# MLP matmuls of 512 tokens in one PSUM bank, with the rest tokens of all batches gathered

**Profile.** One profiled execution on the slowest core, in us unless ns is written; L12 is line 12 of the kernel. 1 busy time (PEld: TensorE's weight loads), 2 busy tenths in 40 slices (PEclk: granted clock), 3 DMA queues, 4 the chain that ended last, 5 costly groups with the idle time before them and its releaser, 6 DMA issues.

```text
span 876.4 us, 17517 instructions
## 1 busy us (share of the span) xinstructions
PE 860.5 (98%) x6368; PEld 824.8 (94%) x6368; DVE 437.5 (50%) x816; ACT 343.7 (39%) x857; POOL 481.8 (55%) x384
## 2 busy tenths in 40 slices
PE   7999999999999999999999999999999999999998
PEld 3565999999999999999999999999999999999998
DVE  1667457556552257555664156645555155423440
ACT  3774344435542235344553235444553233101221
POOL 4655456666674357666665355666665355533540
PEclk9999999999999999999999999999999999999999
DMA  9762634444434243444444234444442422323201
GB/s 262 199 191 88 192 98 125 123 125 125 124 98 137 65 105 88 125 119 122 121 123 122 92 85 124 123 124 124 120 118 88 124 83 85 98 71 85 73 1 55
DMA packets 56911, 99.68 MB, mean 114 GB/s; under 512 B 6656, under 2 KB 16896, under 8 KB 56832
## 3 DMA queue, kind: packets, MB, share of 16 engines
q1 hardware_dynamic: 54528, 93.87, 37.5%
q10 hardware_dynamic: 2304, 4.72, 1.5%
HBM read 91.75 MB, written 6.82 MB: 112 GB/s over the span
## 4 chain that ended last, share of the span: by engine, by line
PE 89%; DMA 3%; POOL 3%; SPq 2%; ACT 2%; issue 1%; DVE 0%; POOLq 0%; ACTq 0%
PE unit_ps L774 76%; PE unit_ps L735 5%; PE o_ps L722 3%; DMA qk_raw<-attn_qk 3%; PE turn_ps L709 2%; PE score_ps L701 2%; PE score_ps L700 2%; POOL k_lo L383 1%; POOL w_lo L366 1%; POOL qk_hi L377 1%; ACT qk_hi L555 1%; SPq L269 1%; SPq L288 0%; ACT tmp L555 0%; SPq L279 0%
## 5 line engine op out<-in xcount | busy, mean ns | idle before, releaser
L366 POOL TENSOR_TENSOR w_lo<-w_raw,w_hi 128x512 fp32r<-128x512 f32 x224 | 325.1, 1461 | 238.5 <-DVE w_hi L435 232.0
L774 PE MATMUL unit_ps<-x_hi,w_hi 128*128 128x288 f32 x1024 | 221.8, 298 | 3.4 <-ACT tmp L555 3.4
L774 PE MATMUL unit_ps<-x_hi,w_lo 128*128 128x288 f32 x1024 | 220.0, 297 | 0.0
L774 PE MATMUL unit_ps<-x_lo,w_hi 128*128 128x288 f32 x1024 | 219.6, 296 | 0.0
L774 PEld LDWEIGHTS unit_ps<-x_hi,w_hi 128*128 128x128 f32 x1024 | 164.9, 190 | 4.3 <-issue 4.3
L774 PE MATMUL unit_ps<-g_hi,w_hi 128*128 128x288 f32 x768 | 165.8, 297 | 0.0
L774 PEld LDWEIGHTS unit_ps<-x_hi,w_lo 128*128 128x128 f32 x1024 | 165.5, 189 | 0.0
L774 PEld LDWEIGHTS unit_ps<-x_lo,w_hi 128*128 128x128 f32 x1024 | 165.4, 189 | 0.0
L774 PE MATMUL unit_ps<-g_hi,w_lo 128*128 128x288 f32 x768 | 164.4, 296 | 0.0
L774 PE MATMUL unit_ps<-g_lo,w_hi 128*128 128x288 f32 x768 | 164.4, 296 | 0.0
L383 POOL TENSOR_TENSOR k_lo<-qk_raw,qk_hi 128x448 fp32r<-128x448 f32 x48 | 65.4, 1362 | 121.1 <-ACT qk_hi L555 121.1
(11 more groups left out here) (48 smaller groups left out, 874.8 us busy)
## 6 DMA issues: line engine op xcount, KB each, us to landing
w_raw<-w SPq DMA_DIRECT2D x80, 256.0 KB, 3.0
qk_raw<-attn_qk SPq DMA_DIRECT2D x96, 208.0 KB, 3.8
w_raw<-w_in SPq DMA_DIRECT2D x64, 256.0 KB, 2.7
w_raw<-w_out SPq DMA_DIRECT2D x64, 256.0 KB, 2.6
w_raw<-w_c SPq DMA_DIRECT2D x32, 256.0 KB, 2.8
v_raw<-attn_v SPq DMA_DIRECT2D x48, 128.0 KB, 3.6
out_t<-tmp ACTq DMA_DIRECT2D x16, 288.0 KB, 2.2
m_raw<-w_last SPq DMA_DIRECT2D x8, 256.0 KB, 5.7
```

The lines of the kernel that those rows point to most:

```text
L366: pool.tensor_tensor(w_lo[:, slot, :], w_raw[:, raw_slot, :], w_hi[:, slot, :].bitcast(F32), ALU.subtract).then_inc(w_lo_made, 1)
L774: last = pe.matmul(unit_ps[u % 2][:, half, 0:HALF], w[:, s % RING, cols], m[:, k0 + k, half * HALF:(half + 1) * HALF], start=first and k = ...
```

**Old kernel.**

| quantity | value |
|---|---|
| median of 3 runs | 878.71 us (878.12 to 879.59) |
| profiled execution | 878.26 us, span 876.4 us |
| granted TensorE clock, mean | 0.998 of full speed |
| PE busy | 860.5 us, 98%, 6,368 matmuls |
| DVE, ACT, POOL busy | 50%, 39%, 55% |
| MLP matmuls (L774) | 5,376 of 288 columns, mean 296 to 298 ns of one |
| idle before MLP matmuls | 3.4 us |

**Reference program.**

```python
def _attn_ref(q, k, v):                      # q, k, v: (4, 8, 576, 64)
    B, H, S, D = q.shape
    window, dilation = 32, 4
    scores = (1.0 / np.sqrt(D)) * np.matmul(q, k.transpose(0, 1, 3, 2))
    pos = np.arange(S)
    rel = pos[:, None] - pos[None, :]
    mask_plain = (rel >= 0) & (rel < window)
    mask_dil = (rel >= 0) & (rel < window * dilation) & (rel % dilation == 0)
    masks = np.stack([mask_plain if h < H // 2 else mask_dil for h in range(H)], axis=0)
    scores = np.where(masks[None, :, :, :], scores, -1000000000.0)
    attn = np.exp(scores - np.max(scores, axis=-1, keepdims=True))
    attn = attn / (np.sum(attn, axis=-1, keepdims=True) + 1e-09)
    return np.matmul(attn, v)

def reference(...):
    x = attn_out.transpose(0, 2, 1, 3).reshape(2304, 512)
    h = x @ moe_w_in                          # 512 x 2048
    x = np.maximum(0.01 * h, h) @ moe_w_out   # 2048 x 512
    a, b = x @ moe2_w1, x @ moe2_w2           # 512 x 1024 each
    return ((a * b) @ moe2_w3) @ moe2_w_out   # 1024 x 1024, 1024 x 512
```

**Patch.** A batch's MLP takes the first 128 tokens of each of its four runs, 512 columns in one matmul and one PSUM bank; there are four such banks instead of two pairs. The last 16 tokens of each run (64 a batch) are copied by ScalarE to rest_hi and rest_lo, and in the last batch each block does a second set of 12 matmuls of 256 columns (4 batches x 64) with the weights then in the ring, into the four banks that the attention used. These have their own evacuation, splits and stores. The loops over the batches are written out on all engines.

```diff
-HALF = S // 2
+MAIN_RUN = P
+MAIN = DILATION * MAIN_RUN
+REST_RUN = RUN - MAIN_RUN
+REST = B * DILATION * REST_RUN
...
+REST_X_AT = {6 + SLOTS * b: [b] for b in range(B - 1)}
+REST_X_AT[SLOTS * (B - 1) - 2] = [B - 1]
...
-        g_hi = sb("g_hi", [P, HF, S], F32R)
-        g_lo = sb("g_lo", [P, HF, S], F32R)
+        g_hi = sb("g_hi", [P, HF, MAIN], F32R)
+        g_lo = sb("g_lo", [P, HF, MAIN], F32R)
...
-        x1_hi = sb("x1_hi", [P, KD, S], F32R)
-        x1_lo = sb("x1_lo", [P, KD, S], F32R)
-        tmp = sb("tmp", [P, TMP, S], F32)
-
+        x1_hi = sb("x1_hi", [P, KD, MAIN], F32R)
+        x1_lo = sb("x1_lo", [P, KD, MAIN], F32R)
+        tmp = sb("tmp", [P, TMP, MAIN], F32)
+
+        rest_hi = sb("rest_hi", [P, KD, REST], F32R)
+        rest_lo = sb("rest_lo", [P, KD, REST], F32R)
+        rest_tmp = sb("rest_tmp", [P, TMP, REST], F32)
...
-        unit_ps = [psum("unit_ps0", [P, 2, 512]), psum("unit_ps1", [P, 2, 512])]
+        unit_ps = [psum(f"unit_ps{i}", [P, 512]) for i in range(BANKS)]
         score_ps = [psum("score_ps0", [P, 512]), psum("score_ps1", [P, 512])]
         turn_ps = psum("turn_ps", [P, 512])
         o_ps = psum("o_ps", [P, 512])
+        rest_ps = [*score_ps, turn_ps, o_ps]
...
+        def wait_rest_copied(eng, u):
+
+            stage, i = UNITS[u]
+            eng.wait_ge({"h": rest_g_made, "x1": rest_x1_lo_made, "a": rest_a_copied, "b": rest_c_made}[stage], i + 1)
...
             def leaky(b, f):
                 u = f
                 dve.wait_ge(h_scaled, of(HF, b, f))
-                t = tmp[:, f % TMP, :].rearrange("p (h n) -> p h n", h=2)
-                dve.tensor_tensor(t, unit_ps[u % 2][:, :, 0:HALF], t, ALU.max).then_inc(g_made, 1)
+                t = tmp[:, f % TMP, :]
+                dve.tensor_tensor(t, unit_ps[u % BANKS][:], t, ALU.max).then_inc(g_made, 1)
+
+            def rest_leaky(f):
+                u = f
+                dve.wait_ge(rest_scaled, f + 1)
+                t = rest_tmp[:, f % TMP, :]
+                dve.tensor_tensor(t, rest_ps[u % BANKS][:, 0:REST], t, ALU.max).then_inc(rest_g_made, 1)
...
+            def copy_rest_x(b):
+
+                act.wait_ge(x_lo_made, groups(b, GROUPS - 1))
+                per = REST // B
+                for x, rest in ((x_hi, rest_hi), (x_lo, rest_lo)):
+                    copy(rest[:, :, per * b:per * b + per].rearrange("p k (r n) -> p k r n", r=DILATION),
+                         x.bitcast(F32).rearrange("p k (r n) -> p k r n", r=DILATION)[:, :, :, MAIN_RUN:]).then_inc(
+                             rest_x_made, 1)
...
             def evacuate(b, stage, i):
 
                 u = UNITS.index((stage, i))
-                ps = unit_ps[u % 2][:, :, 0:HALF]
+                ps = unit_ps[u % BANKS][:]
                 if stage == "b":
                     return
-                act.wait_ge(block_used, blocks(b, last_slot[u]))
-                t = halves(tmp[:, i % TMP, :])
+                if b < B - 1:
+                    act.wait_ge(block_used, blocks(b, LAST_SLOT[u]))
+                else:
+                    act.wait_ge(main_done, u + 1)
+                t = tmp[:, i % TMP, :]
...
+            def rest_evacuate(stage, i):
+
+                u = UNITS.index((stage, i))
+                ps = rest_ps[u % BANKS][:, 0:REST]
+                if stage == "b":
+                    return
+                act.wait_ge(block_used, blocks(B - 1, LAST_SLOT[u]))
+                t = rest_tmp[:, i % TMP, :]
+                if stage == "h":
+                    if i >= TMP:
+                        act.wait_ge(rest_g_lo_made, i - TMP + 1)
+                    act.activation(t, ps, ACT.Copy, scale=0.01).then_inc(rest_scaled, 1)
+                if stage == "x1":
+                    copy(rest_hi[:, i, :], ps).then_inc(rest_x1_hi_made, 1)
...
+                if stage == "y":
+                    act.wait_ge(rest_c_lo_made, CF - TMP + i + 1)
+                    copy(t.rearrange("p (b n r) -> p b r n", b=B, r=DILATION),
+                         ps.rearrange("p (b r n) -> p b r n", b=B, r=DILATION)).then_inc(rest_copied, 1)
+                    act.wait_ge(rest_copied, i + 1)
+                    act.dma_start(out[i].rearrange("p (b s) -> p b s", b=B)[:, :, MAIN:],
+                                  t.rearrange("p (b s) -> p b s", b=B)).then_inc(rest_stored, 16)
...
+            for n in range(B * SLOTS + 2):
+                b, stage, i = ended_at(n - 1) or (None, None, None)
+                b2, stage2, i2 = ended_at(n - 2) or (None, None, None)
+                if stage:
+                    evacuate(b, stage, i)
+                    if b == B - 1:
+                        rest_evacuate(stage, i)
+                for group in groups_at(1, n):
+                    high_pt(*group)
+                for group in groups_at(2, n):
+                    high_x(*group)
+                if stage2 == "h":
+                    high_g(b2, i2)
+                    if b2 == B - 1:
+                        rest_high_g(i2)
...
+                for rest_b in REST_X_AT.get(n, ()):
+                    copy_rest_x(rest_b)
...
+            def main_part(x, k):
+                return x[:, k, :].rearrange("p (r n) -> p r n", r=DILATION)[:, :, 0:MAIN_RUN]
...
                 if first:
-                    if u >= 2:
-                        wait_unit_copied(pe, b, u - 2)
+                    if u >= BANKS:
+                        wait_unit_copied(pe, b, u - BANKS)
                     else:
-                        pe.wait_ge(out_copied, y_copies(b, u - 2))
+                        pe.wait_ge(out_copied, y_copies(b, u - BANKS))
...
                     for n, (w, m) in enumerate(terms):
-                        for half in range(2):
-                            last = pe.matmul(unit_ps[u % 2][:, half, 0:HALF], w[:, s % RING, cols],
-                                             m[:, k0 + k, half * HALF:(half + 1) * HALF],
-                                             start=first and k == 0 and n == 0, stop=final and k == 3 and n == 2)
+                        last = pe.matmul(unit_ps[u % BANKS][:], w[:, s % RING, cols],
+                                         main_part(m, k) if stage == "h" else m[:, k0 + k, :],
+                                         start=first and k == 0 and n == 0, stop=final and k == 3 and n == 2)
+                if b < B - 1:
+                    last.then_inc(block_used, 1)
+                    return
+                if final:
+                    last.then_inc(main_done, 1)
+                if first and u >= BANKS:
+                    wait_rest_copied(pe, u - BANKS)
+                if s == 0:
+                    pe.wait_ge(rest_x_made, 2 * B)
+                hi, lo = (rest_hi, rest_lo) if stage in ("h", "a", "b") else (rest_g_hi, rest_g_lo)
+                for k in range(4):
+                    if stage == "x1" and i == 0:
+                        pe.wait_ge(rest_g_lo_made, k0 + k + 1)
+                    if s == SLOT_AB:
+                        pe.wait_ge(rest_x1_lo_made, k + 1)
+                    if stage == "y" and i == 0:
+                        pe.wait_ge(rest_c_lo_made, k0 + k + 1)
+                    cols = slice(k * P, (k + 1) * P)
+                    terms = [(w_hi, hi), (w_hi, lo), (w_lo, hi)]
+                    for n, (w, m) in enumerate(terms):
+                        last = pe.matmul(rest_ps[u % BANKS][:, 0:REST], w[:, s % RING, cols], m[:, k0 + k, :],
+                                         start=first and k == 0 and n == 0, stop=final and k == 3 and n == 2)
                 last.then_inc(block_used, 1)
...
-            def batch(b, last):
-                for s in range(SLOTS):
-                    for g in [] if last else groups_at(2, s):
-                        values(b + 1, g)
-                    for g in [] if last else groups_at(1, s):
-                        turn(b + 1, g)
-                    for g in [] if last else groups_at(0, s):
-                        scores(b + 1, g)
-                    mlp_block(b, s)
-
-            with pe.Fori(0, B - 1) as b:
-                batch(b, False)
-            batch(B - 1, True)
+            for n in range(B * SLOTS):
+                for group in groups_at(2, n):
+                    values(*group)
+                for group in groups_at(1, n):
+                    turn(*group)
+                for group in groups_at(0, n):
+                    scores(*group)
+                mlp_block(n // SLOTS, n % SLOTS)
```

More of the change, by code:

```diff
@@ L72, in unit_ending @@
     return ("y", (s - SLOT_Y) // 2) if s % 2 == 1 else None
+UNIT_OF, LAST_SLOT = [], {}
+for s in range(SLOTS):
+    UNIT_OF.append(len(LAST_SLOT))
+    if unit_ending(s):
+        LAST_SLOT[len(LAST_SLOT)] = s
 MASKS = "ZCGZGG"
@@ L81 @@
 UNITS = [unit_ending(s) for s in range(SLOTS) if unit_ending(s)]
-assert len(UNITS) % 2 == 0 and SLOTS % RING == 0 and PRE_BLOCKS % RING == 0
+BANKS = 4
+assert len(UNITS) % BANKS == 0 and SLOTS % RING == 0 and PRE_BLOCKS % RING == 0
 def batch_schedule(g):
```

(214 more changed lines are left out.)

16 lines of the change are left out of this document (8 added, 8 removed).

**After the run.** Slower: a run takes 0.66% more time than it did.

| | before | changed |
|---|---|---|
| median (6 runs each) | 878.41 us | 883.99 us |
| range | 876.34 to 879.59 | 881.45 to 886.28 |
| ratio of the times | | 1.0066 (95% interval 1.0043 to 1.0089) |
| profiled execution, its span | 878.26, 876.4 us | 885.93, 883.9 us |
| PE busy | 860.5 us, 98% | 855.5 us, 97% |

The forecast was 841 us, clearly faster. The kernel is 0.7% slower. The two profiled spans lie 7.5 us apart, the medians 5.6 us. The first view is the page of the changed kernel: busy time and count by engine, the clock in slices, and the chain that ended last, by engine and by line. (PE is TensorE and PEld its weight loads, DVE is VectorE, ACT ScalarE, POOL GpSimd, SPq the queue that issues the loads. L890 are the changed kernel's MLP matmuls, L913 those of the rest tokens.)

The account below looks back on a forecast made before the run. TensorE, 98% busy, was taken to bound the kernel. The MLP sum falls 42 us, from 715 to 673, with 4 us allowed for new waits and at most half a microsecond gained at the end: 841 us, range 830 to 856.

Parts of the forecast that it names:

- the sum of the MLP: MLP matmuls on TensorE, start to start: 591 + 82 = 673 us, against 715 before, 42 us less.
- What bounds the kernel: Where the change acts: TensorE, busy 98% at full clock, with only 3.4 us idle before the 5,376 MLP matmuls.
- the term of 4 us for new waits: Off TensorE's path: faster units leave less time at the stage ends, so 4 us were allowed for new waits.
- The columns stay, the matmuls fall from 5,376 to 3,360: MLP: columns kept (4 x 512 + 256 = 4 x 576), 5,376 matmuls become 2,688 of 512 plus 672 of 256.
- Whether a fixed time per matmul is lost: MLP on TensorE: 13 ns lost per 288-column matmul (133 against 120); whether that loss is per matmul decides.
- The strongest way to a slower kernel: MLP: loss proportional to columns, 237 ns at 512, 151 at 256; 738 us, kernel about 902; chance of slower 0.04.
- the 512-column matmul: MLP on TensorE: estimated at 220 ns from one matmul to the next, 591 us in all.
- rows of the product of w_3 and w_last: The one row with 512 columns: two cycles a column, distances of 433 ns against 427, a loss of 6 to 7.
- the cautious figure of 690 us: MLP sum with the loss constant at 13 ns: 609 + 81 = 690 us, 25 us less than before.
- The 256-column matmuls: Rest tokens in the MLP: estimated at 122 ns each, 82 us in all, barely hiding a floor, probably the weight load.
- The unrolling brings little: Loops over batches written out: should bring little; no size given.
- The end: Copy behind the last matmul, 1.18 us before, handles 256 columns instead of 576: worth half a microsecond at most.

**Why the prediction was wrong.**

**Main cause.** The change made the MLP faster by 16.5 us, and new waits of TensorE for the queries and keys of the next batch took 20.8 us back. The loads of queries and keys are issued by the DMA queue when the split of an earlier weight block has released it. In the changed kernel that is 2.3 blocks of matmuls before the scores (median), in the kernel before 2.7, and a block of 12 matmuls of 512 takes 2.7 to 2.9 us instead of 3.2. The landing and the splits behind it did not get shorter: 4.6 us from issue to landing, 0.9 us on ScalarE and 1.2 and 1.0 us on GpSimd. Their slack of 1.11 us fell to 0.05 us, and TensorE waited 25 times, 14.9 us of plain idle time, where it had waited twice, 1.2 us. Each of the 25 groups took 0.24 us more besides its idle time (median), 6 us in all. Issuing the loads three blocks earlier brought the changed kernel from 883.99 to 860.97 us and its attention back to 60.4 us, and the kernel before only from 878.2 to 875.8. That is shown, not argued.

**Where the forecast went wrong.** It took 42 us off the MLP and added 4 us for waits. The profiles have 16.5 us off the MLP, 20.8 us added in the attention and 3.5 us at the start. So the larger miss, 25 us, is in the sum of the MLP, and the one that turned a gain into a loss, 17 us, is in the waits. Either alone would have taken 841 us above the 856 us of the stated range, to 866 and to 858.

**What bounds the kernel: right, but read only where it was.** TensorE bound the kernel before in the MLP. The four banks gave the slack that the forecast expected of them: in the changed kernel no MLP matmul waits. The step that failed is the term of 4 us for new waits; attention took 20.8 us more. The forecast judged ScalarE, VectorE and GpSimd by their busy share (39 to 55%) and TensorE by its idle time of 3.4 us, and left out the one chain that does not shrink with the matmuls, a DMA's latency and the three splits behind it. The profile had it: the load of queries and keys stood in the chain that ended last with 3% of the span, and the scores had already waited for their low part, twice.

**The columns stay, the matmuls fall from 5,376 to 3,360: right.** Whether a fixed time per matmul is lost decides the gain, the forecast said; it is close to fixed. Distances of starts less the columns at 2.4 GHz are 13 ns at 256 columns (119.5 against 106.7), 11 to 13 ns at 288 (131 in the median, 133.4 in the mean of the last batch), and 14 ns at 512 in one run (227 against 213.3; 229 in the mean of the last batch's a/b). The strongest way to a slower kernel, a loss of 11% of the columns (237 ns) with 256-column matmuls on a slow floor (151 ns), did not come about: the kernel is slower, for another reason.

**The sum of the MLP: 673 us forecast, 708 us measured.** The mis-sized term is the 512-column matmul, 220 ns in the forecast, 233.6 ns in the mean (627.9 us over 2,688). The estimate rested on rows of the product of w_3 and w_last, in plain float32, that go at two cycles a column and lose 7 ns, which says nothing of float32r at one cycle a column. The kernel also calls that matmul 64 times and the profile has 128 of them, so each of those rows is half of one. The 13 ns of the 288-column matmuls, used for the cautious figure of 690 us, was the better guide. On top of it, stage h pays for its operand: four runs of 128 tokens out of 144 cost 240 ns, and one run of 512 costs 227 ns in the same place; with that one edit (h is then that of other tokens) the kernel took 877.9 instead of 884.0 us. The forecast did not see the access pattern as a cost at all. The first matmul of a block outside stage h, in batches 0 to 2, is longer too, 257 ns in the median; in the kernel before it was 155 ns instead of 131, so this is no new loss. The 256-column matmuls were put at 122 ns and took 119.5. The MLP of the kernel before was put too low as well, 715 us against 724.6, as its rate was read in the last batch, where nothing lies between the blocks and no loop returns.

The Trainium skill, TensorE: Matmul & The Clock Gate, section Back-to-back issue gap, gives N / 2.4 + 2.5 ns for matmuls on their own, 518 cycles at 512 columns. Here a weight load goes with every float32r matmul, and the traces do not agree with that figure: 227 ns is 545 cycles, and 131 ns at 288 columns is 314 against 288 + 6. The measurement decides.

**The unrolling brings little: it brought 3.4 us, a fifth of what the MLP gained.** At the two returns of its loop TensorE waited 1.8 us and 1.6 us in the kernel before. The profile puts both down to ScalarE's copy of the last unit, but the kernel's text waits there for the copy of the unit before that one (the first row below), which had ended 6.9 us before TensorE went on; the splits of activations and weights that it also waits for had ended by 286.0 us:

```profile
280.99 1.24 ACT L555 ACTIVATE tmp<-unit_ps 128x576 f32<-128x576 f32 x1 [5.16 <-PE unit_ps L774]
...
287.39 1.18 ACT L555 ACTIVATE tmp<-unit_ps 128x576 f32<-128x576 f32 x1 [5.16 <-PE unit_ps L774]
...
289.10 0.52 PE L774 MATMUL unit_ps<-x_hi,w_hi 128*128 128x288 f32 x2 [1.75 <-ACT tmp L555]
```

What is left is the return of the loop itself, and both idle times are gone in the changed kernel. A stretch of 3.4 us at half the clock behind the first one cost some 1.4 us more (what stage h of that batch took over the one behind it). No run unrolled the loops alone.

**The end: right.** From the last matmul 3.6 us instead of 3.8.

**The start, 3.5 us longer, is not settled.** The kernel before took 87.3 us there, without a stretch at half the clock after the first 13.3 us. With one such stretch of 3.4 us, from 25 or 26 us on, the same instructions took 89.8 us in another profile and the changed kernel 90.8 us; the three other kernels with the change had 6.8 us of it and took 92.3 to 92.9 us. So the start goes with how long the low clock lasted in the profiled execution. That it is the whole cause, and whether the change makes that time longer, these few profiles do not show.

**What is left of the forecast.** With the loads three blocks earlier and stage h reading one run the kernel takes 854.4 us. In its profile (855.3 us, 21 less than the 876.4 of before) the MLP is 26.9 us shorter, not 42, the start 5.2 us longer, and attention 0.9 us longer where 4 us were allowed for waits. So with these waits gone the sum of the MLP is what the forecast still had wrong.

**What to carry to other kernels.**

Before a change that makes the bounding engine faster, look for every chain that is timed by that engine's progress but has a latency of its own, a load issued so many blocks ahead above all, and compare its slack with what the blocks in between will lose: here 1.1 us of slack (median) against an issue that came 1.7 us later. Fewer, wider matmuls save a near-fixed time each, so size the saving with the loss seen at the nearest shape of the same type, and count an operand in several runs as a cost. Where the chain that ended last is only for 56% on an engine that is 97% busy, as here, look at what the chain runs through instead: the waits hidden by the busy share were moved away by an earlier issue.

**What the runs showed of the hardware.**

- A float32r matmul of 512 columns starts 227 ns after the one before it when its moving operand is one run, and 240 ns after when it is four runs of 128 with gaps of 16 elements (the same place in two kernels that differ in this alone). The 13 ns are not the same everywhere: the last batch, with four runs too, has 235 ns in the mean, and the changed kernel with its loads issued three blocks earlier has 233 ns in most of batch 0.
- After some waits of TensorE the clock fell. After a wait of 1.47 us the granted clock of the changed kernel was at its lower level (1.2 GHz) for 3.4 us, from 251.6 us on. Timeline of PE there:

```profile
250.21 0.30 PE L814 MATMUL score_ps<-qk_hi 128*96 128x128 f32 x1 [1.47 <-POOL qk_hi L410]
...
251.23 0.39 PE L890 MATMUL unit_ps<-x_lo,w_hi 128*128 128x512 f32 x1
251.46 0.52 PE L890 MATMUL unit_ps<-x_hi,w_lo 128*128 128x512 f32 x1
251.77 0.63 PE L890 MATMUL unit_ps<-x_hi,w_hi 128*128 128x512 f32 x1
252.20 0.63 PE L890 MATMUL unit_ps<-x_lo,w_hi 128*128 128x512 f32 x1
252.62 0.63 PE L890 MATMUL unit_ps<-x_hi,w_lo 128*128 128x512 f32 x1
```

The matmuls then start 430 ns apart instead of 227, some 1.5 us lost. The kernel before has such a stretch 0.6 us behind its wait of 1.75 us, and the changed kernel with one run in stage h has one 0.3 us behind a wait of 1.76 us. The three profiles with early loads, with no wait over 1.3 us between the start phase and the end, have none there. Yet three other waits of 1.4 to 1.9 us in the changed kernel were not followed by one; why this one was, no run here tells.

- A return of the hardware loop left TensorE idle for 1.2 to 1.8 us (four returns in two profiles), although the copy that it waits for there had ended over 6 us before TensorE went on.
